# Gated feed-forward layers in chunks of 512 tokens, with the output product kept open in four PSUM banks

## The diff under test

The token chunks become four of 512 and one of 256. The output product of hidden tile f - 1 is issued right after the gate and value products of tile f, into four accumulations that stay open over the whole chunk, so only two hidden tiles are held. In layer two the hidden tile is the stationary operand and the output weights the moving one, so its result has tokens on partitions and is copied out by ScalarE and stored in rows. The weight units are taken in another order, all 18 of layer two within the last chunk of layer one. The input is split in four parts of one feature tile each. The core of the diff:

```diff
-CH = HALF
-CHUNKS = NTOK // CH
+CH = 512
+SIZES = (512, 512, 512, 512, 256)
+STARTS = (0, 512, 1024, 1536, 2048)
+CHUNKS = len(SIZES)
 KT = DM // P
 FT = FF // P
-TT, TR = 3, CH // 3
-OUT = 16 * 4
-SQ = 32
 UNITS = FT + FT // 2
 EARLY = 8
-AHEAD = 2
+LATE = ((12, 13, 14, 15, 8, 9, 16, 10, 17, 11),
+        (0, 1, 2, 12, 3, 4, 13, 5, 6, 14, 7, 8, 15, 9, 10, 16, 11, 17))
+LATE_SCALAR = (tuple((i,) for i in range(len(LATE[0]))),
+               ((), (0,), (1,), (2, 3), (4,), (5, 6), (7,), (8, 9), (10,), (11, 12), (13,), (14, 15)))
...
-        h_hi = sb("h_hi", [P, FT, CH], F32R)
-        h_lo = sb("h_lo", [P, FT, CH], F32R)
+        h_hi = sb("h_hi", [P, 2, CH], F32R)
+        h_lo = sb("h_lo", [P, 2, CH], F32R)
...
+        SUM_BANK = (0, 0, 0, 0, 0)
+        SPREAD_BANK = (1, 3, 3, 3, 3)
...
+            def late_loads(m):
+                for i, u in enumerate(LATE[m]):
+                    if m == 0 and i < 2:
+                        continue
+                    at = unit_at(m, i)
+                    sp.wait_ge(s_w_lo, at - 1)
+                    load_unit(sp, m, u, slot_of(at)[0])
+            def chunk(n):
+                c = SIZES[n % CHUNKS]
+                first = STARTS[n % CHUNKS]
+                sp.wait_ge(s_x_lo, KT * (n + 1))
+                if n + 1 < CHUNKS:
+                    load_x(n + 1)
+                elif n + 1 < 2 * CHUNKS:
+                    k = n + 1 - CHUNKS
+                    sp.wait_ge(s_y1, 16 * (k + 1))
+                    sp.dma_start(x_raw[:, :, 0:SIZES[k]],
+                                 y1_tokens[:, :, STARTS[k]:STARTS[k] + SIZES[k]]).then_inc(s_x, 16)
+                if n == 0:
+                    late_loads(0)
+                if n == CHUNKS - 1:
+                    late_loads(1)
+                if n < CHUNKS:
+                    sp.wait_ge(s_y, results_before(n + 1))
+                    sp.dma_start(y1_tokens[:, :, first:first + c], sq_y[:, :, 0:c]).then_inc(s_y1, 16)
+                else:
+                    a = first // P
+                    sp.wait_ge(s_y, results_before(n + 1))
+                    sp.dma_start(out_tokens[:, a:a + c // P, :], sq_y[:, 0:c // P, :]).then_inc(s_out, 16)
+            for n in range(2 * CHUNKS):
+                chunk(n)
...
+            def gate_value(n, f):
+                m, c = n // CHUNKS, SIZES[n % CHUNKS]
+                if n % CHUNKS == 0:
+                    pe.wait_ge(s_w_hi, unit_ready(m, f))
+                    pe.wait_ge(s_w_lo, unit_ready(m, f))
+                hi, lo = unit_w(f)
+                at = n * FT + f
+                for a, (bank, free, ready) in enumerate(((G_BANK, s_silu, s_g), (V_BANK, s_h, s_u))):
+                    if at >= 2:
+                        pe.wait_ge(free, at - 1)
+                    if m == 0 and n < CHUNKS - 1 and f == 6 and a == 0:
+                        pe.wait_ge(s_ms, n + 2)
+                    if m == 0 and n < CHUNKS - 1 and f == 9 and a == 1:
+                        pe.wait_ge(s_xn, n + 2)
+                    dst = psum[:, bank + f % 2, 0:c]
+                    for k in range(KT):
+                        if f == 0 and a == 0:
+                            pe.wait_ge(s_x_lo, KT * n + k + 1)
+                        col = (a * KT + k) * P
+                        w_hi, w_lo = hi[:, col:col + P], lo[:, col:col + P]
+                        pe.matmul(dst, w_hi, xs_hi[:, k, 0:c], start=(k == 0), stop=False)
+                        pe.matmul(dst, w_hi, xs_lo[:, k, 0:c], start=False, stop=False)
+                        mm = pe.matmul(dst, w_lo, xs_hi[:, k, 0:c], start=False, stop=(k == KT - 1))
+                    mm.then_inc(ready, 1)
+            def result(n, f):
+                m, c = n // CHUNKS, SIZES[n % CHUNKS]
+                if n % CHUNKS == 0 and f % 2 == 0:
+                    pe.wait_ge(s_w_hi, unit_ready(m, FT + f // 2))
+                    pe.wait_ge(s_w_lo, unit_ready(m, FT + f // 2))
+                pe.wait_ge(s_h_lo, n * FT + f + 1)
+                for d in range(results(n)):
+                    if f == 0 and n > 0:
+                        pe.wait_ge(s_y, results_before(n - 1) + min(d + 1, results(n - 1)))
+                    if m == 0:
+                        dst = psum[:, O_BANK + d, 0:c]
+                        col = slice(d * P, (d + 1) * P)
+                        pe.matmul(dst, wo_hi[:, f, col], h_hi[:, f % 2, 0:c], start=(f == 0), stop=False)
+                        pe.matmul(dst, wo_hi[:, f, col], h_lo[:, f % 2, 0:c], start=False, stop=False)
+                        mm = pe.matmul(dst, wo_lo[:, f, col], h_hi[:, f % 2, 0:c],
+                                       start=False, stop=(f == FT - 1))
+                    else:
+                        dst = psum[:, O_BANK + d, 0:DM]
+                        tok = slice(d * P, (d + 1) * P)
+                        pe.matmul(dst, h_hi[:, f % 2, tok], wo_hi[:, f, :], start=(f == 0), stop=False)
+                        pe.matmul(dst, h_hi[:, f % 2, tok], wo_lo[:, f, :], start=False, stop=False)
+                        mm = pe.matmul(dst, h_lo[:, f % 2, tok], wo_hi[:, f, :],
+                                       start=False, stop=(f == FT - 1))
+                    if f == FT - 1:
+                        mm.then_inc(s_o, 1)
+                if f < FT - 1:
+                    mm.then_inc(s_of, 1)
+            for n in range(2 * CHUNKS):
                 for f in range(FT):
...
+                    gate_value(n, f)
+                    if n < CHUNKS - 1 and f == 5:
+                        pe.wait_ge(s_silu, n * FT + f)
+                        token_sums(n + 1, SUM_BANK[n + 1])
+                    if n < CHUNKS - 1 and f == 8:
+                        pe.wait_ge(s_h, n * FT + f)
+                        spread_rstd(n + 1, SPREAD_BANK[n + 1])
+                    if f > 0:
+                        result(n, f - 1)
+                result(n, FT - 1)
...
+            def unit_hi(m, i):
+                u = LATE[m][i]
+                at = unit_at(m, i)
+                slot, value = slot_of(at)
                 act.wait_ge(s_w_raw[slot], value)
+                if at == EARLY:
                     for par in range(2):
                         act.wait_ge(s_x1[par], 48 * (PAIRS // 2) + 1)
+                if m == 1 and u < FT:
+                    act.wait_ge(s_u, (CHUNKS - 1) * FT + u + 1)
+                if m == 1 and u >= FT:
+                    f = 2 * (u - FT) + 1
+                    if f < FT - 1:
+                        act.wait_ge(s_of, (CHUNKS - 1) * (FT - 1) + f + 1)
+                    else:
+                        act.wait_ge(s_o, results_before(CHUNKS))
+                act.activation(unit_dst(u, 0), w_raw[:, slot, :], ACT.Copy).then_inc(s_w_hi, 1)
...
+            def input_hi(n, k):
+                c = SIZES[n % CHUNKS]
+                act.activation(xs_hi[:, k, 0:c], x_raw[:, k, 0:c], ACT.Copy).then_inc(s_x_hi, 1)
+            def chunk(n):
+                m, c = n // CHUNKS, SIZES[n % CHUNKS]
                 for f in range(FT):
+                    at = n * FT + f
+                    act.wait_ge(s_g, at + 1)
+                    if at >= 2:
+                        act.wait_ge(s_h, at - 1)
+                    act.activation(silu[:, f % 2, 0:c], psum[:, G_BANK + f % 2, 0:c],
                                    ACT.Silu).then_inc(s_silu, 1)
+                    if f == FT - 1 and n < 2 * CHUNKS - 1:
+                        if n + 1 < CHUNKS:
+                            act.wait_ge(s_xn, n + 2)
+                        else:
+                            act.wait_ge(s_x, x_loaded(n + 1))
+                        act.wait_ge(s_u, FT * (n + 1))
+                        input_hi(n + 1, 0)
+                    act.wait_ge(s_h, at + 1)
+                    if f >= 2:
+                        act.wait_ge(s_of, n * (FT - 1) + f - 1)
+                    elif n > 0:
+                        act.wait_ge(s_of if f == 0 else s_o,
+                                    n * (FT - 1) if f == 0 else results_before(n))
+                    act.activation(h_hi[:, f % 2, 0:c], h_raw[:, f % 2, 0:c], ACT.Copy).then_inc(s_h_hi, 1)
+                    if f == 2 and n < CHUNKS - 1:
+                        if n > 0:
                             act.wait_ge(s_y1, 16 * n)
                         squares(n + 1)
+                    if n == 0 and f < len(LATE[0]):
+                        unit_hi(0, f)
+                    if n == CHUNKS - 1:
+                        for i in LATE_SCALAR[1][f]:
+                            unit_hi(1, i)
+                if n < 2 * CHUNKS - 1:
+                    for k in range(1, KT):
+                        input_hi(n + 1, k)
+                if n == CHUNKS - 1:
+                    unit_hi(1, len(LATE[1]) - 2)
+                if n < CHUNKS:
+                    if n > 0:
+                        act.wait_ge(s_y1, 16 * n)
+                    act.wait_ge(s_sq_sum, min(n + 2, CHUNKS))
+                elif n == CHUNKS:
```

(202 more changed lines are left out.)

111 lines of the change are left out of this document (31 added, 80 removed).

## The program it belongs to

```python
def _moe_ref(x, w_gate, w_val, w_out, rms_g):      # x (2304, 512), w_gate and w_val (512, 1536), w_out (1536, 512)
    rms = np.sqrt(np.mean(x * x, axis=-1, keepdims=True) + 1e-06)
    xn = x / rms * rms_g
    g = xn @ w_gate
    silu = g * (1.0 / (1.0 + np.exp(-g)))
    val = xn @ w_val
    return (silu * val @ w_out).astype(np.float32)

def reference(...):
    attn_out = _attn_ref(**attn_kwargs)             # thresholded softmax, all in float32
    x = attn_out.transpose(0, 2, 1, 3).reshape(B * S, H * D)
    x = _moe_ref(x=x, **moe_kwargs)
    return _moe2_ref(x=x, **moe2_kwargs)            # the same, without the normalisation
```

## Baseline

| | |
|---|---|
| time, median of 3 runs | 1266.07 us (1265.38 to 1266.3) |
| the profiled execution, its span | 1264.9 us |
| TensorE matmuls, busy | 1230.1 us (97%), 9008 instructions |
| TensorE weight loads, busy | 1129.3 us (89%) |
| VectorE busy | 535.7 us (42%) |
| ScalarE busy | 457.1 us (36%) |
| GpSimd busy | 278.5 us (22%) |
| ScalarE writing the silu of one 128 x 288 tile | 412 ns |
| VectorE's product of one 128 x 288 tile | 454 ns |

### Profiler output for the unedited kernel

The page is one execution under the profiler, slowest core; times in us unless marked ns, Lnnn a source line. Parts: engine busy times, 40 slices in busy tenths (PEclk is TensorE's granted clock), DMA queues, the critical chain, the costliest instruction groups (busy, mean ns, idle before and its releaser), DMA issues.

```text
span 1264.9 us, 23852 instructions
## 1 busy us (share of the span) xinstructions
PE 1230.1 (97%) x9008; PEld 1129.3 (89%) x9008; DVE 535.7 (42%) x1160; ACT 457.1 (36%) x889; POOL 278.5 (22%) x257
## 2 busy tenths in 40 slices
PE   5899999999999999999999999999999999999998
PEld 4666666665799999999999999999999999999997
DVE  6889889887362222222222326242222212122221
ACT  5787787787532121212121224322121202111120
POOL 4666667665350000000000015330000000000000
PEclk9999999999999999999999999999999999999999
DMA  5455554452421010100101034311011010101011
GB/s 126 99 124 129 124 132 120 108 125 76 116 98 39 2 37 0 37 10 27 37 0 37 0 88 117 122 51 39 4 35 37 0 37 0 37 0 37 0 20 19
DMA packets 114775, 71.05 MB, mean 56 GB/s; under 512 B 62640, under 2 KB 99504, under 8 KB 114736
## 3 DMA queue, kind: packets, MB, share of 16 engines
q1 hardware_dynamic: 114576, 70.21, 21.8%
q10 hardware_dynamic: 160, 0.30, 0.1%
HBM read 47.48 MB, written 14.16 MB: 49 GB/s over the span
## 4 chain that ended last, share of the span: by engine, by line
PE 88%; DVE 5%; issue 3%; ACT 2%; POOL 1%; DMA 0%; SPq 0%; ACTq 0%; DVEq 0%; POOLq 0%
PE psum L616 16%; PE psum L618 16%; PE psum L617 16%; PE psum L631 8%; PE psum L633 8%; PE psum L632 8%; PE psum L524 5%; PE psum L495 5%; PE psum L545 4%; DVE row_sum_eps L882 2%; DVE probs L873 2%; ACT probs_t L716 1%; PE psum L550 1%; ACT probs L708 0%; PE psum L574 0%
## 5 line engine op out<-in xcount | busy, mean ns | idle before, releaser
L616 PE MATMUL psum<-xs_hi,w_hi_a 128*128 128x288 f32 x1024 | 303.1, 296 | 0.0
L617 PE MATMUL psum<-xs_lo,w_hi_a 128*128 128x288 f32 x1024 | 302.1, 295 | 0.0
L618 PE MATMUL psum<-xs_hi,w_lo_a 128*128 128x288 f32 x1024 | 301.2, 294 | 0.0
L957 DVE TENSOR_TENSOR h_raw<-silu,psum 128x288 f32<-128x288 f32 x192 | 87.2, 454 | 483.4 <-PE psum L618 463.2
L787 ACT ACTIVATE silu<-psum 128x288 f32<-128x288 f32 x192 | 79.1, 412 | 541.4 <-PE psum L618 541.3
L631 PE MATMUL psum<-h_hi,wo_hi 128*128 128x288 f32 x768 | 227.1, 296 | 0.0
L633 PE MATMUL psum<-h_hi,wo_lo 128*128 128x288 f32 x768 | 226.5, 295 | 0.0
L632 PE MATMUL psum<-h_lo,wo_hi 128*128 128x288 f32 x768 | 226.2, 294 | 0.0
L618 PEld LDWEIGHTS psum<-xs_hi,w_lo_a 128*128 128x128 f32 x1024 | 192.8, 188 | 0.0
L616 PEld LDWEIGHTS psum<-xs_hi,w_hi_a 128*128 128x128 f32 x1024 | 191.9, 187 | 0.4 <-issue 0.4
L617 PEld LDWEIGHTS psum<-xs_lo,w_hi_a 128*128 128x128 f32 x1024 | 192.2, 188 | 0.0
(11 more groups left out here) (68 smaller groups left out, 1572.4 us busy)
## 6 DMA issues: line engine op xcount, KB each, us to landing
k_raw<-kT SPq DMA_DIRECT2D x30, 288.0 KB, 4.5
q_stack<-q_split SPq DMA_DIRECT2D x60, 144.0 KB, 2.5
w_raw<-wg SPq DMA_DIRECT2D x24, 256.0 KB, 4.2
w_raw<-wv SPq DMA_DIRECT2D x24, 256.0 KB, 4.6
w_raw<-wo SPq DMA_DIRECT2D x24, 256.0 KB, 2.8
x_raw<-x SPq DMA_DIRECT2D x8, 576.0 KB, 4.4
y<-sq_y SPq DMA_DIRECT2D x8, 576.0 KB, 3.3
x_raw<-y SPq DMA_DIRECT2D x8, 576.0 KB, 4.2
```

The source lines that it names most:

```text
L616: pe.matmul(dst, w_hi, xs_hi[:, k, :], start=(k == 0), stop=False)
L617: pe.matmul(dst, w_hi, xs_lo[:, k, :], start=False, stop=False)
L618: mm = pe.matmul(dst, w_lo, xs_hi[:, k, :], start=False, stop=(k == KT - 1))
L957: dve.tensor_tensor(h_raw[:, f % 2, :], silu[:, f % 2, :], psum[:, V_BANK + f % 2, 0:CH], ALU.mult).then_inc(s_h, 1)
```

## Measured

Change in run time: +0.23%.

The kernel after takes 1269.27 us (median of 18 runs, 1267.24 to 1271.63) against 1265.92 us before (18 runs, 1265.17 to 1266.76). The ratio is 1.0023, with a 95% interval of 1.0016 to 1.003: slower by 0.2%. The profiled execution spans 1267.4 us, 2.5 us more than the one before.

A forecast was written before the change was run, and what follows sets the result against it. The prediction took TensorE to bound both layers, busy for all 925.2 us of their stretch. Its terms summed as 1266 - 36 + 11 + 4 - 3 = 1242 us, with a range of 1220 to 1263.

The forecast's parts named there:

- switch of layers: Between layer one and layer two: TensorE waits for weight units in the 256-token chunk, adding about 11 us.
- matmuls of both layers, without waits: TensorE's stretch of both layers: fewer, longer matmuls with the same columns take 889 us, 36 less.
- start of layer one, ends of the other chunks: Input split, 512-token normalisation and each chunk's last hidden tile, start of layer one included: about 4 us more in all.
- end of the kernel: After the last product: two plain copies and one store in rows take about 3 us less than 7.3 us.
- I take the 13 ns as paid per matmul: Layers' matmuls: the 13 ns above 120 ns at 288 columns is paid once per matmul, giving 226 ns at 512.
- The rival that the prediction named: Layers' matmuls: the 13 ns grow with columns, 235 ns at 512, about 1277 us; slower was given 0.09.
- TensorE to stand for about 11 us: Short chunk of layer one, about 51 us long: the sixteenth weight unit comes at 61 us, so TensorE waits.
- 3.7 us per unit: Layer two's weight loads: two buffers turn over in about 7.4 us each, so a unit takes 3.7 us.
- The first unit was put at 5.5 us into the chunk: Layer two's first weight unit was expected some 5.5 us into layer one's 256-token chunk, the start of the 61 us count.
- The waits for the hidden tile's parts: Chunk ends: the last hidden tile's product, high and low parts must fit behind one output tile; within the 4 us term.

## Looking back

### Why the prediction was wrong

The prediction was 1242 us (1220 to 1263), faster; measured were 1269.27 us against 1265.92. Two terms of its sum missed in the same direction, by 18.5 and by 10.5 us.

**The main cause of the outcome.** The longer matmuls do bring about 17.5 us, and the end 3 us, but the switch of layers takes 21.5 us. The 18 weight units of layer two (blocks of 128 x 1024, of which ScalarE writes the high part and GpSimd the low part) are loaded during one 256-token chunk, through two buffers that turn over in 7.4 us each, and ScalarE has to copy 16 of them in that chunk, each ahead of its own next silu or input split. With the loading and splitting of these units left out and nothing else changed, the kernel took 1247.9 us, 21.3 us less, and TensorE no longer waited there. With the sizes reordered so that the units fall into a 512-token chunk it took 1256.1 us, and with a third buffer for raw units 1258.0 us. Whether another order of ScalarE's work would do as much was not tried. In the kernel before the same units were spread over two chunks of 57.4 us and cost nothing.

| term | predicted | measured |
|---|---|---|
| matmuls of both layers, without waits | -36 us | -17.5 us (925.5 to 908.0) |
| switch of layers | +11 us | +21.5 us (14.5 in the short chunk, 7.0 behind it) |
| start of layer one, ends of the other chunks | +4 us | +1.3 us, all of it at the start |
| end of the kernel | -3 us | -2.9 us (7.3 to 4.4) |

The measured terms add to +2.4 us; the spans of the two profiled executions differ by 2.5 us. The 925.5 us run from the first matmul of the layers to the first transposition of the last result (332.10 to 1257.64 us in the profile before). The 908.0 us are 406.3 for the four long chunks of layer one, 51.3 for its short one as measured without the units, 399.9 for four long chunks of layer two at 99.98 us, and 50.5 for the last up to the first copy of the last result.

**The failed step: "I take the 13 ns as paid per matmul".** One size, 288 columns, could not tell a cost per matmul from one per column. (The stretch read for it, to 1257.30 us, ends ten matmuls before the last of the 6912; to the last one it is 926.6 us and 6998 matmuls, with the same mean of 132.4 ns.) At full clock the distances of the gate and value matmuls are 117.8 ns at 256 columns, 132.9 at 288, 175.6 in a kernel with chunks of 384, and 232.6 at 512. A line through them has about 4 ns once and 0.447 ns per column, where 2.4 GHz is 0.417. So joining matmuls saves about 4 ns for each one less and not 13. The rival that the prediction named, a cost growing in proportion (235 ns), was nearly right about the distance; of the 36 us it took away about half, since a part is paid once per matmul and the output matmuls, about 230 ns on average, are a little closer. With the operands in bfloat16 the distance fell to 215.9 ns and the kernel took 1206.5 us in one run, so the part that grows belongs to the 4-byte operands; by which path, the moving operand or the weight load, stays open. It is not the traffic of the other engines: with VectorE, ScalarE and GpSimd all idle the gate and value matmuls of 512 columns followed at 232.3 ns, and with one of them at work at 233.6 (output matmuls: 227.5 and 230.1). And it is absent at half clock (427 ns for 512 columns).

The Trainium skill, "TensorE: Matmul & The Clock Gate", section "Back-to-back issue gap", gives as the gap of an isolated matmul of N columns N / 1.2 ns at the cold clock and N / 2.4 + 2.5 ns at the warm one. The half-clock matmuls here agree (427 ns), and so do those in bfloat16 (215.9 and 109.2 ns). The 4-byte ones (float32r) do not at full clock: 232.6 ns where the formula gives 215.8, and the measurement decides.

**The switch, "TensorE to stand for about 11 us".** The mechanism was right: 3.7 us per unit was forecast, and units 0 to 15 took 56.2 us, 3.74 each. The size was off in two ways. The first unit was put at 5.5 us into the chunk and came at 11.0: the 1 MB result of the chunk before and the 1 MB input of the next go ahead of it in the same queue and take 5.9 and 7.6 us to land. And idleness costs more than itself: TensorE was idle for 15.7 us, in seven waits of up to 4.1 us, and around the last of them the granted clock was 0.50 for 10.2 us, with 3.4 us more around 790 us. Ten matmuls behind the longest wait followed each other at 427 ns in place of 232. In all TensorE worked for 9.6 us at half clock, worth about 4.4 us by these two distances (an estimate), and that is most of the 5.8 us by which the loss exceeds the idleness.

**Low parts behind GpSimd.** This was not in the prediction. While GpSimd splits a unit, VectorE's low part of a 256-column hidden tile takes 1.61 us on average (10 of them) in place of 0.42; its product, which reads PSUM, stays at 0.42. The kernel before had this too (2.5 us in place of 0.45), and its TensorE never waited. Alone it cost little in the hidden tiles: with three buffers six of ten low parts still took 1.5 to 1.9 us, and TensorE waited 0.8 us for them in that chunk. At the split of the next input it did matter: the part that TensorE's longest wait ended on took 2.4 us in place of 0.68, so about 1.8 of those 4.1 us are its share (an estimate from the two durations). With three buffers three parts of 0.69 us took 6.3 us, and the chunk behind the short one still took 8 us more than the next. The Trainium skill, "SBUF — State Buffer", section "SBUF: two separate sides", says that a VectorE operation with two SBUF inputs and a GpSimd operation that reads SBUF exclude each other for a whole instruction; this trace agrees, with 0.42 us against 1.5 to 2.6 for the operation with two SBUF inputs, and 0.42 against 0.42 for the one with an input in PSUM, which ran while GpSimd did.

**What held.** The waits for the hidden tile's parts that were feared at the ends of the other chunks did not come: the 512-token chunks ran their 432 matmuls without a gap, and the last chunk had one of 0.1 us, so one tile of distance is enough. The end came out at 2.9 us less against 3 forecast.

### What to carry to other kernels

Before matmuls are joined into longer ones, take the distance of matmuls at two sizes, for the type at hand: a surplus seen at one size does not say whether it is paid per instruction or per column. When chunks of unequal size are laid out, give the shortest one no work with a pace of its own; compare units x time per unit with the length of the chunk that has to take them, and count from the moment the first transfer lands, behind whatever is queued ahead. An in-order engine that both serves TensorE and takes transfers passes every late transfer on to TensorE, and a few microseconds of idleness may be paid again at half clock.

### What the runs showed of the hardware

- Gate and value matmuls with 4-byte operands, 128 x 128 weights and a weight load each follow at 117.8, 132.9, 175.6 and 232.6 ns for 256, 288, 384 and 512 columns at a granted clock of 1.00; with bfloat16 at 109.2 and 215.9 ns for 256 and 512; at a granted clock of 0.50, 427 ns for 512 columns of 4 bytes.
- The granted clock of TensorE fell to 0.50 from 805.3 to 815.5 us, after idle stretches of 1.8 and 2.7 us at 798 and 801 us and with one of 4.1 us inside; it was at 0.50 for 3.4 us from 788.3 us too, behind a wait of 2.75 us. The three waits before that one (0.5, 1.6 and 2.4 us, with 8.8 us of matmuls between them) left it at 1.00.
- A VectorE subtraction with both inputs in SBUF takes 0.42 us for 256 columns and 0.69 for 512; during GpSimd's work on a weight unit 1.5 to 2.6 us and up to 2.9 us, while GpSimd's own operation goes from 2.4 to 2.8 us.
